# Attention scores as three products on two row halves of the array, with the keys split over the partitions

**Trace summary.** The page is one execution under the profiler, slowest core; times in us unless marked ns, Lnnn a source line. Parts: engine busy times, 40 slices in busy tenths (PEclk is TensorE's granted clock), DMA queues, the critical chain, the costliest instruction groups (busy, mean ns, idle before and its releaser), DMA issues. The chain is left out here.

```text
span 938.7 us, 15391 instructions
## 1 busy us (share of the span) xinstructions
PE 875.1 (93%) x5408; PEld 715.8 (76%) x5408; DVE 486.9 (52%) x831; ACT 385.6 (41%) x911; POOL 344.0 (37%) x209
## 2 busy tenths in 40 slices
PE   4969989999989799898998999999999999999998
PEld 3646767767767577676764789998989998989997
DVE  5948868789878888778852521321221321321111
ACT  4746756666657666666641441111111111111110
POOL 5578466866568665786204651000000000000000
PEclk9989999999999999999999999999999999999999
DMA  6687877899786988889556600000000000000101
GB/s 251 167 206 216 232 220 198 210 243 244 214 223 180 243 230 222 207 202 240 141 134 198 222 1 1 35 1 1 35 1 1 34 0 0 34 0 5 30 1 34
DMA packets 129666, 118.60 MB, mean 126 GB/s; under 512 B 10336, under 2 KB 112736, under 8 KB 129632
## 3 DMA queue, kind: packets, MB, share of 16 engines
q1 hardware_dynamic: 129632, 118.14, 46.5%
HBM read 56.75 MB, written 4.72 MB: 65 GB/s over the span
## 5 line engine op out<-in xcount | busy, mean ns | idle before, releaser
L831 DVE SCALAR_TENSOR_TENSOR hT<-trio,hT 128x384 fp32r<-128x384 f32 x96 | 53.5, 557 | 274.4 <-ACT hT L775 274.4
L354 PE MATMUL solo<-pT,v_keysA 128*64 128x256 f32 x576 | 164.2, 397 | 28.7 <-DMA pT<-stage 27.4
L688 PE MATMUL trio<-w_hi,hT 128*128 128x512 f32 x576 | 179.1, 392 | 0.0
L775 ACT ACTIVATE hT<-trio 128x384 fp32r<-128x384 f32 x96 | 47.3, 492 | 306.2 <-PE trio L677 306.2
L502 DVE TENSOR_REDUCE part_max<-trio 128x1 f32<-128x768 f32 x144 | 136.2, 946 | 69.8 <-PE trio L323 68.8
L354 PE MATMUL solo<-pT,v_keysB 128*64 128x256 f32 x576 | 164.2, 397 | 0.0
L516 DVE STREAM_TRANSPOSE stage<-probs 128x768 f32<-128x768 f32 x144 | 139.9, 971 | 17.4 <-DMA pT<-stage 15.5
L677 PE MATMUL trio<-uT_hi,w_hi 128*128 128x384 f32 x384 | 131.0, 341 | 0.0
L677 PE MATMUL trio<-uT_lo,w_hi 128*128 128x384 f32 x384 | 129.4, 337 | 0.0
L677 PE MATMUL trio<-uT_hi,w_lo 128*128 128x384 f32 x384 | 128.8, 335 | 0.0
L449 ACT ACTIVATE probs<-trio,neg_max 128x768 f32<-128x768 f32 x144 | 128.8, 894 | 0.0
(11 more groups left out here) (83 smaller groups left out, 1476.5 us busy)
## 6 DMA issues: line engine op xcount, KB each, us to landing
pT<-stage SPq DMA_DIRECT2D x256, 120.0 KB, 3.8
pT<-stage SPq DMA_DIRECT2D x256, 96.0 KB, 2.2
q_rawA<-in_q_dram SPq DMA_DIRECT2D x16, 576.0 KB, 7.8
k_rawA<-in_k_dram SPq DMA_DIRECT2D x16, 576.0 KB, 6.8
q_rawB<-in_q_dram SPq DMA_DIRECT2D x16, 576.0 KB, 11.5
k_rawB<-in_k_dram SPq DMA_DIRECT2D x16, 576.0 KB, 9.2
w_raw<-in_moe_w_ch_dram SPq DMA_DIRECT2D x16, 512.0 KB, 9.6
v_keysA<-in_v_dram SPq DMA_DIRECT2D x16, 288.0 KB, 3.0
```

The lines of the kernel that those rows point to most:

```text
L354: mm = pe.matmul(ps_out[x * D:(x + 1) * D, 0:2 * P].rearrange("p (a n) -> p a n", a=4), v_keys[x][p][:, kt, :], pT[w][:, kt, :, s:s + 2, : ...
L688: mm = pe.matmul(ps_acc[:, n, :], hT[:, a, f % 2, n * P:(n + 1) * P], w2[b][:, f, :], start=(f == 0 and e == 0), stop=(f == NF - 1 and e = ...
L775: nc.scalar.activation(hT[:, 0, f % 2, :], ps_h[:, f % 2, 0:C3], ACT.Relu).then_inc(h_hi, 1)
L831: nc.vector.scalar_tensor_tensor(out=hT[:, 1, f % 2, :], in0=ps_h[:, f % 2, 0:C3], scalar=0.0, in1=hT[:, 0, f % 2, :].bitcast(F32), op0=AL ...
```

**Old kernel.**

| | before |
|---|---|
| median of 3 runs | 939.42 us (934.62 to 941.01) |
| the profiled execution | 940.48 us, span 938.7 us |
| TensorE busy over the span | 875.1 us, 93% |
| VectorE busy | 486.9 us |
| ScalarE busy | 385.6 us |
| GpSimd busy | 344.0 us |
| from 300 to 400 us: TensorE, VectorE, GpSimd busy | 90.49, 81.80, 61.78 us |
| the same stretch: DMA share | 0.87 |
| maximum over the late chunks (L502) | 144 times, 946 ns |
| maximum over the early chunk (L504) | 144 times, 545 ns |
| joining and negating the two (L506) | 144 times, 155 ns |
| VectorE idle before L502 | 69.8 us |

**Reference program.**

```python
q_pool = q.reshape(B, H, S // 2, 2, D).mean(axis=3)
scores = D ** -0.5 * q_pool @ k.transpose(0, 1, 3, 2)
attn = softmax(scores)            # minus the row maximum, 1e-9 added to the sum
x = attn @ v                      # heads side by side: (4, 576, 512)
h = x.transpose(0, 2, 1) @ U @ V
u = x + h.transpose(0, 2, 1)
out = u + relu(u @ w_ch1) @ w_ch2
```

**Modification.** The keys are no longer doubled over the partitions. Half of the keys lie on partitions 0 to 63 and the other half on 64 to 127, and the high part and the rest of the keys are two tensors. The scores are high x high, high x rest and rest x high, each as two matmuls on 64 rows, one for either half of the keys; the fourth product (rest x rest) is dropped. A half writes a bank of its own: 384 late and 192 early columns. The scale leaves the queries and goes into the exponentials, so the negated maximum is multiplied by it. The early scores and the output change banks: the output and its transposition now share one. The value products of a pair's first query half move into the next pair, in pieces of three key tiles. GpSimd cuts queries before keys, and the order of the DMA issues changes.

```diff
-                    parts = [(x, at, h) for x, at in query_cols(t) for h in range(2)]
-                    for e, (x, at, h) in enumerate(parts):
-                        mm = pe.matmul(chunk_bank(p, t, c), qT[x][p][h][:, at:at + P], kT[x][p][:, c * C3:(c + 1) * C3],
-                                       start=(e == 0), stop=(e == len(parts) - 1))
-                    mm.then_inc(scores_full, 1)
+                    terms = [(x, at, a, b) for x, at in query_cols(t) for a, b in ((0, 0), (0, 1), (1, 0))]
+                    for early in range(2):
+                        if early and not (begin and t == 0):
+                            pe.wait_ge(probs_early, n)
+                        for e, (x, at, a, b) in enumerate(terms):
+                            for half in range(2):
+                                rows = slice(half * D, (half + 1) * D)
+                                to = ps_early[:, half, :] if early else late_bank(p, t)[:, half, :]
+                                cols = slice(C3, KC) if early else slice(0, C3)
+                                mm = pe.matmul(to, qT[x][p][a][rows, at:at + P], kT[x][p][b][rows, cols],
+                                               start=(e == 0), stop=(e == len(terms) - 1))
+                        mm.then_inc(scores_full, 1)
...
-            ps_early, ps_probs = trio[0][:, 2:3, 0:C3], trio[1][:, 2:3, 0:C3]
-            ps_turn, ps_out = solo[1], solo[0]
+            ps_early, ps_probs, ps_out = duo[:, :, 0:EC], trio[1][:, 2, 0:C3], trio[0][:, 2, :]
...
-            PIECES = [(0, 1), (1, 3), (3, 6), (6, 9)]
-            W0_AT = {7: 0, 8: 1}
-            W0_AFTER = {0: 2, 1: 3}
-            W1_AT = {2: 0, 3: 1, 4: 2, 5: 3}
-            COPY_AT = {2: 0, 6: 1}
-            TURN_AT = 6
+            PIECES = [(0, 3), (3, 6), (6, 9)]
+            W0_AT = {0: 0, 1: 1, 2: 2}
+            W1_AT = {4: 0, 5: 1, 6: 2}
+            COPY_AT = {3: 0, 7: 1}
+            TURN_AT = 7
...
-                                         ACT.Exp, bias=neg_max[:, t:t + 1], accum_out=row_sum[:, p, 0, t:t + 1]
+                                         ACT.Exp, bias=neg_max[:, t:t + 1], scale=SCALE, accum_out=row_sum[:, p, 0, t:t + 1]
...
-                    nc.vector.tensor_reduce(neg_max[:, t:t + 1], part_max[:, t, :], AX_X, ALU.max,
-                                            negate=True).then_inc(max_ready, 1)
+                    nc.vector.scalar_tensor_tensor(out=neg_max[:, t:t + 1], in0=part_max[:, t, 0:1],
+                                                   scalar=part_max[:, t, 1:2], in1=scales[:, :], op0=ALU.max,
+                                                   op1=ALU.mult).then_inc(max_ready, 1)
...
-                nc.gpsimd.memset(scales[:, :], SCALE).then_inc(pool_step, 1)
+                nc.gpsimd.memset(scales[:, :], -SCALE).then_inc(pool_step, 1)
```

More of the change, by code:

```diff
@@ L60, in pooled_attention_mixer @@
         trio = [whole.enter_context(nc.psum_tensor(f"trio{n}", [P, 3, BANK], F32)) for n in range(2)]
-        solo = [whole.enter_context(nc.psum_tensor(f"solo{n}", [P, BANK], F32)) for n in range(2)]
+        duo = whole.enter_context(nc.psum_tensor("duo", [P, 2, BANK], F32))
+        solo = [duo[:, n, :] for n in range(2)]
         def x_tile(t, g):
@@ L87, in pooled_attention_mixer @@
             LATE_KTS = 3 * LATE
-            k_raw = [sb(f"k_raw{x}", [P, S]) for x in "AB"]
+            KC = S // 2
+            EC = C3 // 2
+            k_raw = [sb(f"k_raw{x}", [P, KC]) for x in "AB"]
             q_raw = [sb(f"q_raw{x}", [P, 2, SQ]) for x in "AB"]
-            q_sum, q_scaled = sb("q_sum", [P, SQ]), sb("q_scaled", [P, SQ])
-            kT = [[sb(f"kT{x}{p}", [P, S], F32R) for p in range(2)] for x in "AB"]
+            q_sum = [sb(f"q_sum{x}", [P, SQ]) for x in "AB"]
+            kT = [[[sb(f"kT{x}{p}_{h}", [P, KC], F32R) for h in ("hi", "lo")] for p in range(2)] for x in "AB"]
             qT = [[[sb(f"qT{x}{p}_{h}", [P, QCOLS], F32R) for h in ("hi", "lo")] for p in range(2)] for x in "AB"]
@@ L122, in pooled_attention_mixer @@
             probs_turned = sem("probs_turned")
-            pT_done = [sem(f"pT_done{c}") for c in range(3)]
+            pT_done = sem("pT_done")
             staged, early_used = sem("staged"), sem("early_used")
@@ L163, in query_cols, with turned @@
                 return [(0, MIX * P), (1, 0)]
-            def turned(t, c):
-                return (pT[half_of(t)][:, 3 * c:3 * c + 3, :, SLOT[t], :],
-                        ps_probs[:, c - LATE, :].rearrange("p (k a n) -> p k a n", k=3, a=4))
+            def turned(t):
+                return (pT[half_of(t)][:, LATE_KTS:NKT, :, SLOT[t], :],
+                        ps_probs.rearrange("p (k a n) -> p k a n", k=3, a=4))
             def each_pair(eng, body):
@@ L214, in _ @@
                     load_q(x, 1)
+                for x in range(2):
                     sp.wait_ge(k_cut[x], 1)
                     load_k(x, 1)
-                sp.dma_start(u_ab[:, :, :, :], moe_U).then_inc(u_in, 16)
                 def pair(m, p, first, last):
                     i = 2 * m + p
+                    ahead = not (isinstance(i, int) and i >= PAIRS - 2)
                     if not first:
                         move(i - 1, 1 - p, 1)
+                    if ahead and not first:
+                        for x in range(2):
+                            sp.wait_ge(q_added[x], i + 2)
+                            load_q(x, i + 2)
                     move(i, p, 0)
+                    if first:
+                        for x in range(2):
+                            sp.wait_ge(q_added[x], i + 2)
+                            load_q(x, i + 2)
+                    if ahead:
+                        for x in range(2):
+                            sp.wait_ge(k_cut[x], i + 2)
+                            load_k(x, i + 2)
                     if not last:
@@ L228, in pair @@
                             load_v(x, i + 1, 1 - p)
[L229 to L234, removed]
+                    if first:
+                        sp.dma_start(u_ab[:, :, :, :], moe_U).then_inc(u_in, 16)
                 each_pair(sp, pair)
@@ L238, in _ @@
                 move(PAIRS - 1, 1, 1)
-                sp.wait_ge(k_cut[0], PAIRS)
-                sp.dma_start(v_ab_raw[:, :], moe_V).then_inc(v_ab_in, 16)
+                sp.wait_ge(q_added[0], PAIRS)
+                sp.dma_start(v_ab_raw[:, :, :].rearrange("p e s -> p (e s)"), moe_V).then_inc(v_ab_in, 16)
                 sp.wait_ge(u_in, 16)
@@ L253, in _ @@
                 pool.wait_ge(q_in[1], 16)
-                nc.gpsimd.tensor_tensor(q_scaled[:, :], q_raw[1][:, 0, :], q_raw[1][:, 1, :], ALU.add
+                nc.gpsimd.tensor_tensor(q_sum[1][:, :], q_raw[1][:, 0, :], q_raw[1][:, 1, :], ALU.add
                                         ).then_inc(q_added[1], 1)
-                pool.wait_ge(k_hi[1], 1)
-                nc.gpsimd.tensor_tensor(kT[1][0][D:P, :], k_raw[1][D:P, :], kT[1][0][D:P, :].bitcast(F32), ALU.subtract
-                                        ).then_inc(k_cut[1], 1)
                 def cut_keys(x, j, p):
                     pool.wait_ge(k_in[x], 16 * (j + 1))
-                    nc.gpsimd.tensor_tensor(kT[x][p][:, :], k_raw[x][:, :], ones[:, :].broadcast_to([P, S]), ALU.mult
+                    nc.gpsimd.tensor_tensor(kT[x][p][0][:, :], k_raw[x][:, :], ones[:, :].broadcast_to([P, KC]), ALU.mult
                                             ).then_inc(k_hi[x], 1)
                     pool.wait_ge(k_hi[x], j + 1)
-                    nc.gpsimd.tensor_tensor(kT[x][p][D:P, :], k_raw[x][D:P, :], kT[x][p][D:P, :].bitcast(F32),
+                    nc.gpsimd.tensor_tensor(kT[x][p][1][:, :], k_raw[x][:, :], kT[x][p][0][:, :].bitcast(F32),
                                             ALU.subtract).then_inc(k_cut[x], 1)
@@ L272, in cut_queries @@
                     at = slice(x * HALF, x * HALF + SQ)
-                    nc.gpsimd.tensor_tensor(q_sum[:, :], q_raw[x][:, 0, :], q_raw[x][:, 1, :], ALU.add
+                    nc.gpsimd.tensor_tensor(q_sum[x][:, :], q_raw[x][:, 0, :], q_raw[x][:, 1, :], ALU.add
                                             ).then_inc(q_added[x], 1)
                     pool.wait_ge(q_added[x], j + 1)
[L276 to L279, removed]
+                    nc.gpsimd.tensor_tensor(qT[x][p][0][:, at], q_sum[x][:, :], ones[:, :].broadcast_to([P, SQ]),
                                             ALU.mult).then_inc(q_hi[x], 1)
                     pool.wait_ge(q_hi[x], j + 1)
-                    nc.gpsimd.tensor_tensor(qT[x][p][1][:, at], q_scaled[:, :], qT[x][p][0][:, at].bitcast(F32),
+                    nc.gpsimd.tensor_tensor(qT[x][p][1][:, at], q_sum[x][:, :], qT[x][p][0][:, at].bitcast(F32),
                                             ALU.subtract).then_inc(q_cut[x], 1)
@@ L292, in pair @@
                     else:
-                        pool.wait_ge(scores_full, 3 * tiles(i, 0))
+                        pool.wait_ge(scores_full, 2 * tiles(i, 0))
```

(128 more changed lines are left out.)

14 lines of the change are left out of this document (5 added, 9 removed).

**Estimate beforehand.** The prediction took TensorE to hold the attention part, about the first 500 us. Its terms, -26 -15 +8 +6, summed to -27 us, giving 912 us, range 893 to 932.

**Outcome.** Change in run time: +4.8%.

The changed kernel took 985.27 us (980.61 to 990.43, 4 runs) beside 940.21 us for the kernel before (934.62 to 944.94). The ratio is 1.0483, with a 95% interval of 1.0403 to 1.0562: slower by nearly 5%, where 912 us had been forecast. The profiled execution took 990.43 us, its span 988.6.

A forecast was written before the change was run, and what follows sets the result against it.

The forecast's parts named there:

- shorter score products: Attention scores on TensorE: a tile falls from about 1.05 to 0.89 us, 0.16 us x 160, 26 us less.
- vanished waits on moved probabilities: TensorE in the attention: most waits for moved transposed probabilities go, some 20 us over the stage, 15 us taken.
- the single output bank: Attention output: its transposition waits for ACT's copy, perhaps 0.5 us a pair, 8 us more.
- the new way of joining the maxima: VectorE's negated maximum becomes a two-operand instruction: 0.25 us added on part of the tiles, 6 us more.
- strongest rival: Every negated maximum takes the 787 ns median, 91 us on the max-to-exp chain: about 960 us; slower given 0.08.
- 70 us of VectorE's idle time: In the rival case, the part of the 91 us delay on the max-to-exp chain that fits into VectorE's idle time.
- Row halves run side by side: Score products on TensorE: two row halves overlap, so a tile costs 3 x 0.175 plus 3 x 0.12, 0.89 us.
- TensorE idle for 24 us in 300: Attention, 100 to 400 us: TensorE idle only 24 us, so it holds this part and the change acts on it.

**Why the prediction was wrong.**

The forecast was 912 us, made of four terms: 26 us less for shorter score products, 15 less for vanished waits on moved probabilities, 8 more for the single output bank and 6 more for the new way of joining the maxima. Measured were 985.27 us, 73 more. Two steps failed, by about equal amounts.

**The main cause is the instruction that joins the two maxima.** The prediction priced it at 6 us, as 0.25 us on part of the tiles; it cost 43. With the join of before put back (a reduction over the two numbers, one VectorE instruction, which leaves the scale out of the maximum), and nothing else touched, the changed kernel took 942.31 us instead of 985.27. The two-operand form reads two tensors from SBUF, and whenever GpSimd was in one of its instructions (1.15 to 1.41 us each) VectorE stood until that one ended, to within 0.03 us. Over 144 tiles it took 65.8 us instead of 22.3: 9 us because the form itself is longer (0.22 us against 0.155) and 34 us of waiting. The reduction reads one tensor and took 153 to 156 ns in all 144 tiles, GpSimd busy or not. The Trainium skill states the rule in "SBUF — State Buffer", Who interferes with whom: a VectorE instruction with two SBUF inputs contends with a GpSimd instruction that reads SBUF, and a reduction never does on trn2. The trace agrees with both halves.

**Why it reached the end.** The prediction had named such a delay as its strongest rival, with 91 us of it and a time of 960, and had then set 70 us of VectorE's idle time against it. That was the error: idle time summed over the run is no slack for a delay that falls elsewhere. GpSimd's 13 us per pair began as soon as the last scores of the old pair were done, and so lay beside the joins of tiles 8, 0, 1 and 2. There VectorE also normalises the output, and two of the tiles that TensorE works on meanwhile have no value products. In the steps from the join of tile 8 to that of tile 0, and from there to that of tile 1, the profile shows no idle time of VectorE in any of ten pairs, with either instruction. One such step with the reduction, from join to join:

```profile
306.45 0.15 DVE L500 TENSOR_REDUCE neg_max<-part_max 128x1 f32<-128x2 f32 x1
306.52 0.97 DVE L510 STREAM_TRANSPOSE stage<-probs 128x768 f32<-128x768 f32 x1
307.42 0.65 DVE L527 TENSOR_TENSOR X<-trio,inv_sum 128x512 f32 x1
307.99 0.94 DVE L496 TENSOR_REDUCE part_max<-trio 128x1 f32<-128x768 f32 x1
308.86 0.54 DVE L498 TENSOR_REDUCE part_max<-duo 128x1 f32<-128x384 f32 x1
309.43 0.15 DVE L500 TENSOR_REDUCE neg_max<-part_max 128x1 f32<-128x2 f32 x1
```

Read from the starts of the join, averaged over nine pairs, the steps up to the joins of tiles 0, 1 and 2 took 3.59, 4.09 and 4.94 us, and 2.98, 3.03 and 3.42 with the reduction: 3.2 of the 3.4 us that a pair lost. The joins that begin these steps, of tiles 8, 0 and 1, took 0.60, 1.09 and 0.82 us longer than the reduction, so the first two steps grew by that delay, within 0.03 us. With GpSimd's work started four tiles later and the same instruction, the kernel took 950.85 us. In the kernel before, the instruction alone cost 26 us (966.58), though VectorE spent 66 us more on it; TensorE has value products there in all tiles of a pair but one, which would hide a part, but no run tested that by itself.

**The clock took a share.** From 100 to 410 us TensorE stood once in every pair for 2.0 to 2.1 us, after two tiles with little work. In the pair at 306 us the granted clock from 309 to 312 us was 0.57, and from 309 to 311 us 0.50, the lower of its two levels (1.2 and 2.4 GHz): value products came 0.42 us apart instead of 0.21. With the reduction the wait there was 0.95 us and the clock stayed at 1.00. The value products of that tile took 2.58 us (309.27 to 311.85) instead of 1.45 with the reduction. The step to tile 2, whose scores stand behind them, grew by 1.52 us, 0.70 more than the delay of the join before it. That is of the size of this second effect; no run separated the two.

**What was right, as mechanisms.** Row halves run side by side, and a tile's products come 0.17 and 0.11 us apart, where 0.175 and 0.12 had been estimated. The waits of TensorE for moved probabilities fell from 14.0 us in 300 to none in the list. The single output bank, charged with 8 us, shows little of it: the transposition of the output starts 0.39 us behind that of the probabilities, against 0.33 before.

**The second step that failed: counting TensorE's products as time at the end.** Without the instruction the forecast would have been about 33 us under the kernel before; with the reduction put back the changed kernel measured 942.31 us, about as long as the kernel before. The prediction read "TensorE idle for 24 us in 300" as "TensorE sets the time". But in part of the tiles VectorE was just as full. In the kernel before, averaged over ten pairs, VectorE was idle for 0.93, 0.76, 2.58 and 0.90 us in the steps to the joins of tiles 2, 5, 6 and 7, and not at all in the steps to tiles 0, 1, 3, 4 and 8. In the changed kernel with the reduction it was never idle in the steps to tiles 0, 1, 3 and 5. A step in which VectorE never pauses takes as long as VectorE's own work. With the third of the score products left out as well, the steps to tiles 0, 1 and 5 took 2.98, 3.03 and 2.38 us, exactly as with all three.

What TensorE saves in such a tile it spends waiting, because the early scores of the next tile have one buffer and start only when this tile's early exponentials are done, and these need VectorE's maximum. In the changed kernel with the reduction, the last late product and the first early one behind it, from TensorE's timeline:

```profile
309.25 0.35 PE L326 MATMUL trio<-kTB_hi,qTB_lo 64*128 64x384 f32 x2
310.55 0.36 PE L326 MATMUL duo<-kTB_hi,qTB_hi 64*128 64x192 f32 x2 [0.95 <-ACT probs L442]
```

This wait came to 27.9 us from 100 to 400 us, against 9.4 for the same wait before. In that stretch some 30 us were to be gained (14.0 of waits, and 1.6 us in each of ten pairs); 18.5 of them came back here. The list counts only idle time behind the modelled end of a product: from start to start, the last late and the first early product lie 0.59 us apart in the mean of ten pairs, 0.33 in the kernel before, and 0.18 where nothing waits. So counted, 24 us came back here. A pair took 29.76 us against 29.44 in all. The test by dose points the same way: with one of three products left out, 45 us of TensorE's time, the kernel took 932.0 us, 10 us less, and the wait grew to 39.0, with a somewhat lower clock beside it.

The steps to tiles 7 and 8 are the other way round: there TensorE, with its value products, never waits, and VectorE is idle for 1.36 and 1.33 us. Which arrangement of the work would bring the saving to the end stays open. Spreading the value products over more tiles did not do it (944.50 us), but it brought a new wait of ScalarE of 24.8 us in 300 and so doesn't rule it out.

**What to carry to other kernels.**

Before a VectorE instruction on a critical chain gets a second operand from SBUF, look at what GpSimd does at that moment, and price it by the longest instruction there, however small its own work is; a form with one tensor operand is worth some care. Slack has to be read at the place where the delay falls, tile by tile, not summed over the run. And before a saving on the busiest engine is counted, look for tiles in which another engine never pauses: there shorter work buys only longer stops, here at a single-buffered value.

**What was not expected of the hardware.**

A small size is no protection from the wait for GpSimd: an instruction on one number per partition took 219 ns at least and up to 1458 ns in the changed kernel, and up to 2574 ns when it was put into the kernel before, whose GpSimd instructions run to 2.65 us.

The length of a pause alone does not tell what the clock does, either. In the kernel before TensorE stood six times for over 1.4 us between 100 and 400 us. Behind the pauses of 3.85, 1.81 and 2.30 us the granted clock fell to 0.50 within two microseconds. Behind those of 1.49, 2.86 and 2.52 us it stayed at 1.00. In the changed kernel all ten pauses of 2.02 to 2.07 us between 100 and 410 us were followed by value products at half pace within a microsecond.
